# The products of two MLP layers, interleaved matmul by matmul between PSUM banks

### What does this kernel compute?

```python
def _moe_ref(x, w_in, w_out):            # layer 1: 512 -> 2048 -> 512
    h = x @ w_in
    neg = h <= -1.0
    pos = h >= 1.0
    g = np.where(pos, h, np.where(neg, 0.0, (h + 1.0) ** 2 / 4.0))
    return (g @ w_out).astype(np.float32)

def _moe2_ref(x, w1, w2, w3, w_out):     # layer 2: 512 -> 1024 -> 1024 -> 512
    a = x @ w1
    b = x @ w2
    h = a * b @ w3
    return (h @ w_out).astype(np.float32)

def reference(...):
    x = attention(q, k, v) as [3072, 512]   # state = gamma * state + k v; y = scale * q state
    x = _moe_ref(x, ...)
    return _moe2_ref(x, ...)
```

### What was edited?

In layer 1, where a step has both an `up` and a `down`, their matmuls are now issued in turn: one of `up(j)`, one of `down(j - 2)`, twelve times. `up` and `down` became generators that yield after each matmul, and `alternately` drives them. Each one's waits are met when its own first matmul comes. `up(0)`, `up(1)`, `down(14)` and `down(15)` still run alone. In layer 2 the loops of `gate_up` are turned inside out, so that the two banks take turns. The signals that a bank is finished still follow the last matmul into it. The amount of work is the same, and the other engines' programs are unchanged.

```diff
@@ in up(i, t, j), after each matmul into h_ps[j % 2]
-                last.then_inc(h_done, 1)
+                        if (kc, (w, x)) == (KD - 1, PASSES[-1]):
+                            last.then_inc(h_done, 1)
+                        yield
@@ in down(i, t, j), after each matmul into acc_ps[m]
-                    if j == J1 - 1 and m < KD - 1:
-                        last.then_inc(x1_done, 1)
-                last.then_inc(down_done, 1)
+                        if (w, x) == PASSES[-1]:
+                            if j == J1 - 1 and m < KD - 1:
+                                last.then_inc(x1_done, 1)
+                            elif m == KD - 1:
+                                last.then_inc(down_done, 1)
+                        yield
+
+            def alternately(*parts):
+
+                for _ in zip(*parts, strict=True):
+                    pass
+                for part in parts:
+                    next(part, None)
@@ layer1_tile(i, t)
                 for j in range(J1):
-                    up(i, t, j)
                     if j >= 2:
-                        down(i, t, j - 2)
+                        alternately(up(i, t, j), down(i, t, j - 2))
+                    else:
+                        alternately(up(i, t, j))
                     for stage_name, c in ATTN_AT.get(j, []) if attention else []:
                         attn_stage[stage_name](i, t + 1, c)
-                down(i, t, J1 - 2)
-                down(i, t, J1 - 1)
+                alternately(down(i, t, J1 - 2))
+                alternately(down(i, t, J1 - 1))
@@ gate_up(i, t, j)
-                for which, (bank_, done) in enumerate(((h_ps[j % 2], a_done), (attn_ps[j % 2], b_done))):
-                    weights = layer2_slot(which, j)
-                    for kc in range(KD):
-                        for w, x in PASSES:
-                            last = nc.tensor.matmul(bank_[:, 0:TILE], weights[:, w, kc * P:(kc + 1) * P],
+                for kc in range(KD):
+                    for w, x in PASSES:
+                        for which, (bank_, done) in enumerate(((h_ps[j % 2], a_done), (attn_ps[j % 2], b_done))):
+                            last = nc.tensor.matmul(bank_[:, 0:TILE],
+                                                    layer2_slot(which, j)[:, w, kc * P:(kc + 1) * P],
                                                     x_parts[:, t % 2, x, kc, :],
                                                     start=(kc == 0 and (w, x) == PASSES[0]),
                                                     stop=(kc == KD - 1 and (w, x) == PASSES[-1]))
-                    last.then_inc(done, 1)
+                            if (kc, (w, x)) == (KD - 1, PASSES[-1]):
+                                last.then_inc(done, 1)
```

### Where does the old version spend its time?

The page is one execution under the profiler, slowest core; times in us unless marked ns, Lnnn a source line. Parts: engine busy times, 40 slices in busy tenths (PEclk is TensorE's granted clock), DMA queues, the critical chain, the costliest instruction groups (busy, mean ns, idle before and its releaser), DMA issues.

```text
span 1084.8 us, 16374 instructions
## 1 busy us (share of the span) xinstructions
PE 1072.6 (99%) x6528; PEld 1028.9 (95%) x6528; DVE 514.2 (47%) x900; ACT 337.1 (31%) x633; POOL 0.2 (0%) x4
## 2 busy tenths in 40 slices
PE   7999999999999999999999999999999999999998
PEld 5899999999999999999999999999999999999997
DVE  6768755656556566475566476222222212222211
ACT  5535433333333243243333354222222222222211
POOL 0000000000000000000000000000000000000000
PEclk9999999999999999999999999999999999999999
DMA  8844321212121121211120142101101010101000
GB/s 268 250 144 147 97 69 42 64 48 60 42 69 40 39 69 42 64 50 42 59 72 17 40 147 67 59 14 46 50 10 58 0 58 0 58 0 58 1 30 30
DMA packets 75467, 68.33 MB, mean 63 GB/s; under 512 B 3600, under 2 KB 60944, under 8 KB 75408
## 3 DMA queue, kind: packets, MB, share of 16 engines
q1 hardware_dynamic: 70032, 59.07, 17.7%
q10 hardware_dynamic: 5376, 8.39, 2.1%
HBM read 52.76 MB, written 14.68 MB: 62 GB/s over the span
## 4 chain that ended last, share of the span: by engine, by line
PE 96%; DMA 2%; DVE 1%; SPq 1%; issue 0%; ACT 0%; DVEq 0%
PE h_ps L424 25%; PE acc_ps L443 25%; PE h_ps L505 12%; PE attn_ps L505 12%; PE acc_ps L532 12%; PE attn_ps L375 3%; PE attn_ps L403 2%; PE h_ps L460 2%; PE attn_ps L392 2%; PE attn_ps L399 1%; DMA stage<-in_w_t 1%; DMA attn_work<-in_k_t 1%; SPq L280 1%; DVE q_parts L731 0%; DVE k_parts L735 0%
## 5 line engine op out<-in xcount | busy, mean ns | idle before, releaser
L424 PE MATMUL h_ps<-x_parts,slots_a 128*128 128x384 f32 x1536 | 288.2, 337 | 1.7 <-issue 1.7
L443 PE MATMUL acc_ps<-g_parts,slots_b 128*128 128x384 f32 x1536 | 284.3, 334 | 0.0
L424 PEld LDWEIGHTS h_ps<-x_parts,slots_a 128*128 128x128 f32 x1536 | 265.7, 188 | 7.1 <-issue 6.0
L443 PEld LDWEIGHTS acc_ps<-g_parts,slots_b 128*128 128x128 f32 x1536 | 267.9, 188 | 0.0
L859 DVE TENSOR_TENSOR gate<-gate,attn_ps 128x384 f32<-128x384 f32 x64 | 35.4, 554 | 259.6 <-PE attn_ps L505 259.6
L505 PE MATMUL h_ps<-x_parts,slots_a 128*128 128x384 f32 x768 | 144.8, 337 | 0.0
L505 PE MATMUL attn_ps<-x_parts,slots_a 128*128 128x384 f32 x768 | 143.4, 334 | 0.0
L532 PE MATMUL acc_ps<-slots_b,g_parts 128*128 128x512 f32 x576 | 142.0, 393 | 0.0
L505 PEld LDWEIGHTS h_ps<-x_parts,slots_a 128*128 128x128 f32 x768 | 136.2, 188 | 4.8
L505 PEld LDWEIGHTS attn_ps<-x_parts,slots_a 128*128 128x128 f32 x768 | 134.0, 188 | 0.0
L602 ACT CAST g_parts<-gate 128x384 fp32r<-128x384 f32 x128 | 65.7, 514 | 206.8 <-PE acc_ps L443 117.9
(11 more groups left out here) (46 smaller groups left out, 544.6 us busy)
## 6 DMA issues: line engine op xcount, KB each, us to landing
qkv<-in_k SPq DMA_DIRECT2D x24, 256.0 KB, 2.7
qkv<-in_v SPq DMA_DIRECT2D x24, 256.0 KB, 2.9
qkv<-in_q_t SPq DMA_DIRECT2D x24, 256.0 KB, 3.7
attn_work<-in_k_t SPq DMA_DIRECT2D x24, 256.0 KB, 2.9
x_scratch<-attn_work ACTq DMA_DIRECT2D x8, 768.0 KB, 3.9
attn_work<-x_scratch SPq DMA_DIRECT2D x8, 768.0 KB, 5.1
out<-qkv SPq DMA_DIRECT2D x24, 256.0 KB, 2.1
stage<-in_w_out SPq DMA_DIRECT2D x19, 256.0 KB, 3.3
```

The lines of the kernel that those rows point to most:

```text
L424: last = nc.tensor.matmul(h_ps[j % 2][:, 0:TILE], slots_a[:, j, w, kc * P:(kc + 1) * P], x_parts[:, t % 2, x, kc, :], start=(kc == 0 and ( ...
L443: last = nc.tensor.matmul(acc_ps[m][:, 0:TILE], slots_b[:, j, w, m * P:(m + 1) * P], g_parts[:, j % 2, x, :], start=(j == 0 and (w, x) == ...
```

### What were the times without the change?

| what | value |
|---|---|
| device time, median of 3 | 1087.33 us |
| profiled execution: its span | 1084.8 us |
| TensorE busy (PE) | 1072.6 us, 99% |
| TensorE weight loads (PEld), overlapped | 1028.9 us, 95% |
| VectorE busy (DVE) | 514.2 us, 47% |
| ScalarE busy (ACT) | 337.1 us, 31% |
| chain that ended last | TensorE 96% |
| `up` L424, 1536 matmuls of 384 columns | 288.2 us busy |
| `down` L443, 1536 matmuls of 384 columns | 284.3 us busy |
| `gate_up` L505, 768 + 768 matmuls of 384 columns | 144.8 + 143.4 us busy |
| `down2` L532, 576 matmuls of 512 columns | 142.0 us busy |

### Faster or slower?

Slower: a run takes 1.7% more time than it did.

The changed kernel takes 1106.45 us (median of 4 runs, 1104.91 to 1107.2) against 1087.53 us for the kernel before beside it (median of 4). The ratio is 1.0168, with a 95% interval of 1.0152 to 1.0184: slower by 18.9 us, or 1.7%. The spans of the profiled executions, 1103.1 and 1084.8 us, differ by 18.3 us, and the granted clock is 1.0 in both.

A forecast was written before the change was run, and what follows sets the result against it. TensorE, busy 99% of the span, was taken to bound the kernel. 1087.3 us plus 16 for the waits (2.05 a tile, eight tiles) plus 1 for the first tile gave about 1104.5 us, range 1097 to 1111.

The forecast's parts named there:

- The pace would not change: Paired matmuls, both layers: blocks of twelve stay at about 2.08 us; nothing counted for bank changes, under 0.01 us.
- At a tile's end, TensorE waits 1.0 us, plus 0.1 to refill: Before down(15) in layer 1: only down(14), 2.08 us, covers the 3.10 us gate chain; about 1.0 us wait plus refill.
- Where a tile begins, 0.85 us, plus 0.1: Before down(0) in layer 1: up(1) and one matmul of up(2), 2.25 us, precede it; about 0.85 us wait plus refill.
- In the middle of a tile the chain fits: Layer 1, mid-tile: the gate chain has a whole pair, 4.16 us, and fits; VectorE attention work uses the remaining slack.
- 1 us more in the first tile: First tile of layer 1, where weight splits are added: an allowance of 1 us more.
- Nothing in layer 2: Layer 2: copy, product and cast need under 2 us, the cast's result due after 2.08 us; nothing counted.
- The rival that was priced at 56 us: All 4224 paired matmuls: alternation removes 13 ns each, 56 us, ending at about 1048 us; faster given 0.04.

### Why was the prediction right?

The prediction was 1104.5 us, in a range of 1097 to 1111; measured were 1106.45 us. The main cause of the slowdown is that interleaving moves the end of one block of matmuls and the beginning of the other against each other. Where a tile begins and ends, TensorE therefore waits for the gate chain, the five operations of ScalarE and VectorE that turn a bank of `up` into g for `down`: twice a tile and about 1.0 us each time, 16 us over eight tiles (with the hardware loop written out in both kernels, so that nothing else differs, layer 1 takes 629.5 us against 613.5). The other 2.3 us of the 18.3 that the profiles differ by come with the hardware loop. The mechanism was foreseen; that the sum came within 2 us is in part luck, since several small errors of either sign stand in it.

- **The pace would not change.** Right. The step was read from blocks that change bank once and four times and take the same 2.08 us. With 12 changes in a down block, and with 1, the kernel took 1087.47 and 1087.13 us, beside 1087.84 and 1087.53 for the kernel before. Layer 2, in which every matmul now changes bank, took the same 404.0 us.
- **At a tile's end, TensorE waits 1.0 us, plus 0.1 to refill.** The mechanism is right, the wait is forecast 0.1 us too long: down(15) is 0.90 us late and the block behind it 0.13 us more. The forecast put 2.08 us, down(14) alone, between the last matmul of up(15) and down(15). But up(15) ends one matmul ahead of down(13), so it is 13 matmuls, 2.25 us, against a chain of 3.10 us. With the last pair of each tile alone interleaved in layer 1 the kernel lost 9.4 us.
- **Where a tile begins, 0.85 us, plus 0.1.** A little low: down(0) is 0.99 us late, and the refill takes 0.11. g is ready when it was forecast, 5.18 us after the tile's first matmul, but the matmul that waits for it starts 0.14 us later. With the loop written out it starts 0.05 us later. This error and that at the tile's end nearly cancel: 1.85 us of waits a tile were forecast, and 0.90 + 0.99 = 1.89 us came.
- **In the middle of a tile the chain fits.** Right for the changed kernel, but by less than it sounded. With steps 2 and 15 issued in blocks again the kernel took 1088.93 us and not 1087.8, because g of step 1 came some 0.1 us late behind attention work; with step 3 in blocks too it took 1087.32 us beside 1087.84. In the changed kernel the wait at the beginning of the tile has put everything behind it off, and g of step 1 is ready at 560.19 us, a microsecond before down(1) starts (561.22).
- **1 us more in the first tile.** Wrong: that tile grew by no more than its two waits (143.45 - 65.05 = 78.4 us before, 145.43 - 64.99 = 80.4 us after).
- **Nothing in layer 2.** Right, 404.0 us in both.
- **Left out: the hardware loop.** TensorE's two turns of its loop over the middle six tiles (its jumps back to the loop's beginning) had 0.84 and 0.85 us of idle time without a recorded cause before and 1.60 and 1.97 us after. Written out, the loop gave back 2.3 us of layer 1 in the kernel before and 4.6 in the changed one. The difference is 2.3 us of the 18.3. Some 0.5 us of it are not at the turns: they are the later start behind the wait at a tile's beginning (0.14 against 0.05 us, six tiles). The 1 us for the first tile, which did not come, made up for part of this term. The forecast came to 17.2 us in all; the profiled executions differ by 18.3 and the medians by 18.9, and the 0.6 us between these two are not explained.

That banks have no part in it is shown by the opposite test as well. With the down block put ahead of the up block and no alternation in layer 1, the positions at the tile's edges are those of the changed kernel to within one matmul (0.17 us), and the kernel took 1108.53 us. And that the wait is for the gate chain is shown by its length: 0.59 us less of it brought 10.0 us, 0.59 us more cost 11.9 us, where 16 waits x 0.59 are 9.4 us.

The rival that was priced at 56 us, that the 173 ns of each matmul beyond the 160 ns of 384 columns are a cost of staying in one bank, is refuted by the down blocks with 1, 4 and 12 changes of bank, which all take 2.08 us. What the 13 ns are is not settled; they grow with the columns, as nine matmuls of 512 columns in layer 2 (908.22 to 910.30 us in the kernel before) take the same 2.08 us as twelve of 384 (231 and 173 ns each).

Why the turn of the loop costs more in the changed kernel stays open. Its last wait is met 2.2 us before the tile's end, where in the kernel before g was ready 2.8 us ahead of it, so TensorE's sequencer has less of a lead at the jump. But a kernel with just this late wait had 1.39 and 1.34 us at the turns, and kernels without any had 0.84 to 1.39, so the lead explains at best a part. The Trainium skill, Runtime: NRT & Kernel Launch, section Instruction fetch mechanics, says that a taken branch to code outside the prefetched window stalls until that is fetched. This trace agrees in that the idle time stands only at the turns and goes when the loop is written out; it does not show the fetch itself.

### What carries over to other kernels?

Before two blocks of matmuls are interleaved, look up for each block when its result is due and when its inputs are due: interleaving delays the first block's last matmul by nearly the length of the second, and advances the second's first matmul by nearly the length of the first (here 2.08 us less one matmul). In a software pipeline the steady state often has the slack for that and the edges do not, and a loss at the edges is paid once a tile; keeping two of sixteen steps in blocks there took away all but 1.1 of the 18.9 us, and three all of it. A list without waits says nothing on how near the next wait is. Here one slack, that until `up` may write its bank again, was 0.13 us. One more operation of 0.59 us in each step on VectorE, an engine that was busy 47% of the time, cost the kernel before 10.3 us, about half of it in the first tile.

### What was not expected of the hardware?

- The recorded idle time of TensorE understates what a wait costs by about a quarter of a microsecond: with the loop written out, the changed kernel's 16 waits read 11.6 us and cost 16.0 us (629.5 - 613.5). The last matmul's modelled end hides 0.16 to 0.21 us (a matmul 0.90 us late has 0.74 us of idle time before it, one 0.99 us late 0.78), and the first matmuls after a wait lose another 0.1. The Trainium skill, Perfetto Trace Analysis, section Tensor Engine Instruction, says that TensorE's end times are estimated and not observed; the rows here agree, since starts 0.17 us apart have durations of 0.33 us.
- The busy time of a line depends on its neighbours: the same 1536 matmuls read 288.2 us in blocks and 485.9 us when they alternate with another line's, at the same pace of 0.173 us.
- Two turns of a hardware loop on TensorE cost 2.3 us in the kernel before, 1.2 us each, and the profile recorded 1.7 us of it. In the other kernels without waits at the tiles' edges it recorded 1.7 to 2.5 us.
- In the loop's tiles of the changed kernel the matmul that waits for g at a tile's beginning starts 0.14 or 0.15 us after g is ready; in the last tile, outside the loop, and with the loop written out it is 0.05 or 0.06 us. What takes the time is not shown.
